# Attention as a stage of its own, and a first up projection of seven half-size products per block of 1024 tokens

## The diff under test

1. All of attention stands in front, in 12 steps of two chunks, which belong to two different sequences. Each operand (q, k, natural k, v) has its own buffer and load, three slots deep. The values' decay moves from GpSimd to ScalarE (eight activations a step), the state's decay from VectorE to GpSimd; a step that opens its sequences has the decay of q in its mask, a table of its own. PSUM holds both chunks' results, and ScalarE copies them once.
2. The first feed-forward goes in three blocks of 1024 tokens. Its up projection takes two slices of hidden columns and both halves of the tokens and the input width, and forms seven half-size products (42 matmuls) in place of 48 matmuls. VectorE adds the quadrants; two of the four are kept in SBUF (`stash`) for a second pass of `down` over the other half of the tokens.
3. w_in is no longer kept in SBUF: it is loaded again in each block, 512 KB a pair of slices, and GpSimd forms its sums and low parts. The tokens of blocks 1 and 2 are stored to HBM by attention and loaded again; VectorE forms their sums.
4. The second feed-forward keeps its form; its weights and banks lie elsewhere.

```diff
-            for j in range(NB):
-                up(j, 0)
-                up(j, 1)
-                for f in range(NF1):
-                    if f + 2 < NF1:
-                        up(j, f + 2)
-                    if j < NB - 1:
-                        n = CB * (j + 1) + f // 4
-                        if f % 4 == 0:
-                            scores(n)
-                        if f % 4 == 1:
-                            values(n)
-                            if n % NC < NC - 1:
-                                key_values(n)
...
-                    down(j, f)
+            for s in range(NS):
+                scores(s)
+                if s % NC < NC - 1:
+                    key_values(s)
+                values(s)
+
+            for blk in range(NBLK):
+                for i in range(NFP):
+                    n = NFP * blk + i
+
+                    def between():
+                        if i > 0:
+                            down(blk, 0, 2 * i - 1)
+                        elif blk > 0:
+                            down(blk - 1, 1, NF1 - 1)
+
+                    up_pair(n, between)
+                    down(blk, 0, 2 * i)
+                down(blk, 1, 0)
+                down(blk, 0, NF1 - 1)
+                for f in range(1, NF1 - 3):
+                    down(blk, 1, f)
...
+            def up(n, i, bank, a, b, first):
...
+                for k in range(2):
+                    one = slice(k * P, (k + 1) * P)
+                    hi, lo = u_hi[n % 2][:, a, one], u_lo[n % 2][:, a, one]
+                    nc.tensor.matmul(bank, hi, x_hi[:, b, k, :], start=(first and k == 0), stop=False, skip_group_check=True)
+                    nc.tensor.matmul(bank, lo, x_hi[:, b, k, :], start=False, stop=False, skip_group_check=True)
+                    done = nc.tensor.matmul(bank, hi, x_lo[:, b, k, :], start=False, stop=(k == 1), skip_group_check=True)
+                done.then_inc(part_done, 1)
...
+            def up_pair(n, between):
...
+                up(n, P1, X, A11, B11, True)
...
+                up(n, P6, Y, S2, T2, True)
+                pe.wait_ge(p1_kept, n + 1)
+                up(n, P2, X, A12, B21, False)
...
+                up(n, P5, W, S1, T1, True)
+                pe.wait_ge(h_summed, sums(n, U2))
+                up(n, P7, Y, S3, T3, False)
+                between()
+                pe.wait_ge(h_summed, sums(n, U3))
+                up(n, P4, Y, A22, T4, False)
+                pe.wait_ge(h_summed, sums(n, H22))
+                up(n, P3, W, S4, B22, False)
...
+            def values(s):
+                slot = s % SLOTS
+                pe.wait_ge(v_decayed, s + 1)
+
+                pe.wait_ge(att_copied, 2 * s)
+                for one in range(2):
+                    pe.wait_ge(masked, 2 * s + 1 + one)
```

More of the change, by code:

```diff
@@ L19 @@
 TB = 512
-NB = TOK // TB
 CB = TB // C
@@ L49, in place @@
             return nc.alloc_sbuf_tensor_at(name, [P, cols], dt, offset=at)
+        K2 = 2048
         CONST_AT = region(640)
[L53 to L65, removed]
+        WHI_AT = region(NF1 * K2)
+        WLO_AT = region(NF1 * K2)
+        RING_AT = region(4 * 7 * 1024)
+        XH_AT = region(14 * K2)
+        XL_AT = region(14 * K2)
+        STASH_AT = region(NF1 * K2)
+        E_AT = region(3 * K2)
+        GH_AT = region(3 * K2)
+        GL_AT = region(3 * K2)
+        P1_AT = region(2 * K2)
+        U2_AT = region(K2)
+        U3_AT = region(K2)
         STATS_AT = region(320)
@@ L140, in ps_y_all @@
[L140 to L154, removed]
+        wd_hi = place("wd_hi", NF1 * 512, f32r, WHI_AT)[:, :].rearrange("p (n c) -> p n c", c=512)
@@ L163, in states, with loads, kn_loads, kvs @@
-        def states(n):
-            return n - n // NC
-        X, Y, W = ps[:, 2, :], ps[:, 3, :], ps[:, 0, :]
+        def loads(s):
+            return s // SLOTS + 1
+        def kn_loads(s):
+            return len([z for z in range(s + 1) if z % SLOTS == s % SLOTS and z % NC < NC - 1])
+        def kvs(s):
+            return s - s // NC
+        def decays(s):
+            return s - s // NC
+        def stores(s):
+            return (s - CB) // SLOTS + 1
+        def up_bank(blk):
+            return 4 * (blk % 2)
@@ L241, in sums, with quads, raw_ready @@
             return 5 * u + i
+        def quads(n, i):
+            return 4 * n + i
         def after(order, slot):
             return order.index(slot) + 1
[L247 to L251, removed]
+        def raw_ready(engine, blk):
+            if blk == 0:
+                engine.wait_ge(att_copied, 2 * CB)
+            elif blk < NBLK:
+                engine.wait_ge(x_raw_in, 16 * blk)
+            else:
+                for k in range(KD):
+                    engine.wait_ge(w3_in[k], 16)
         block = ctx.enter_context(nc.Block())
@@ L293, in _ @@
+            for s in range(SLOTS):
+                load_step(s)
+            load_u(0)
+            load_wd(0)
+            load_wd(1)
+            for s in range(SLOTS, NS):
+                load_step(s)
+                if s - SLOTS >= CB:
+                    store_x(s - SLOTS)
+            load_u(1)
+            for f in range(2, 8):
+                load_wd(f)
+            for s in range(NS - SLOTS, NS):
+                store_x(s)
             sp.dma_start(gln_sb[:, :], g_ln).then_inc(gln_in, 16)
@@ new lines, in sum_u @@
+            def sum_u(n, i):
+                raw = u_raw[n % 2]
+                to, a, b, op = ((S3, A11, S1, ALU.subtract), (S1, S1, A22, ALU.add),
+                                (S2, S1, A11, ALU.subtract), (S4, A12, S2, ALU.subtract))[i]
+                if i == 0:
+                    pool.wait_ge(u_raw_in[n % 2], 16 * (n // 2 + 1))
+                else:
+                    pool.wait_ge(u_summed, 4 * n + i)
+                if n >= 2 and to == S4:
+                    pool.wait_ge(part_done, products(n - 2, P3))
+                nc.gpsimd.tensor_tensor(raw[:, to, :], raw[:, a, :], raw[:, b, :], op).then_inc(u_summed, 1)
@@ L495, in down, with scores @@
-            def down(j, f):
-                n = j * NF1 + f
-                if f == 0:
-                    if j == 0:
-                        pe.wait_ge(state_done, states(CB))
-                    else:
-                        pe.wait_ge(x2_act, 2 * j)
-                        pe.wait_ge(x2_dve, 2 * j)
-                if j == 0:
-                    pe.wait_ge(w_lo_done, down_count(f))
-                pe.wait_ge(gh_done, n + 1)
+            def scores(s):
+                slot = s % SLOTS
+                pe.wait_ge(k_in[slot], 16 * loads(s))
+                if s % NC > 0:
+                    pe.wait_ge(q_decayed, decays(s))
+                else:
+                    pe.wait_ge(q_in[slot], 16 * loads(s))
+                for one in range(2):
+                    if s > 0:
+                        pe.wait_ge(masked, 2 * s - 1 + one)
+                    q, k = q_sb[slot][:, one, :], k_sb[slot][:, one, :]
+                    for hh in range(HH):
+                        for h in (hh, HH + hh):
+                            c = slice(hh * C, hh * C + C)
+                            last = nc.tensor.matmul(ps_scores(one, h), k[rows(h), c], q[rows(h), c], start=True, stop=True)
+                    last.then_inc(scores_done, 1)
@@ new lines, in key_values @@
+            def key_values(s):
+                slot = s % SLOTS
+                pe.wait_ge(v_decayed, s + 1)
+                pe.wait_ge(kn_in[slot], 16 * kn_loads(s))
+                pe.wait_ge(state_summed, kvs(s))
+                for one in range(2):
+                    k, v = kn_sb[slot][:, one, :], v_sb[slot][:, one, :]
+                    for hh in range(HH):
+                        for h in (hh, HH + hh):
+                            c = slice(h * D, (h + 1) * D)
+                            last = nc.tensor.matmul(ps_kv[rows(h), one, hh, :], k[:, c], v[:, c], start=True, stop=True,
+                                                    skip_group_check=True)
+                last.then_inc(kv_done, 1)
@@ new lines, in values @@
+            def values(s):
+                slot = s % SLOTS
+                pe.wait_ge(v_decayed, s + 1)
+                pe.wait_ge(att_copied, 2 * s)
+                for one in range(2):
+                    pe.wait_ge(masked, 2 * s + 1 + one)
+                    for h in range(H):
+                        last = nc.tensor.matmul(ps_y(one, h), v_sb[slot][:, one, h * D:(h + 1) * D], A[s % 2][:, one, h, :],
+                                                start=(one == 0 and h % HH < 2), stop=(s % NC == 0), skip_group_check=True)
+                if s % NC > 0:
+                    pe.wait_ge(state_done, kvs(s))
+                    for one in range(2):
+                        for pair in range(2):
+                            for half in range(2):
+                                for odd in range(2):
+                                    h = HH * half + 2 * pair + odd
+                                    hh = h % HH
```

(216 more changed lines are left out.)

767 lines of the change are left out of this document (316 added, 451 removed).

## What the kernel has to compute

```python
state = gamma * state + k[t] v[t]^T          # attention with decay, per head, 64x64 state
y[t] = scale * q[t] @ state                  # -> x, 3072 x 512
h = x @ w_in                                 # first feed-forward, 512 -> 2048
g = where(h > 0, h, exp(min(h, 0)) - 1)
x2 = g @ w_out                               # 2048 -> 512
h = x2 @ w_in2                               # second feed-forward, 512 -> 1024
ln = layernorm(h * softmax(h)) * g_ln
out = ln @ w_out2                            # 1024 -> 512
```

## The kernel as it stood

| | before |
|---|---|
| median of 3 runs | 891.65 us (891.29 to 891.72) |
| profiled execution: its time | 891.52 us |
| profiled execution: its span | 889.7 us |
| granted TensorE clock, mean | 0.998 |
| PE busy | 880.3 us (99%), 4998 matmuls |
| DVE busy | 447.5 us (50%) |
| ACT busy | 327.6 us (37%) |
| POOL busy | 182.1 us (20%) |
| chain that ended last | PE 95%, DVE 3%, issue 1% |

### Profiler output for the unedited kernel

One profiled execution on the slowest core, in us unless ns is written; L12 is line 12 of the kernel. 1 busy time (PEld: TensorE's weight loads), 2 busy tenths in 40 slices (PEclk: granted clock), 3 DMA queues, 4 the chain that ended last, 5 costly groups with the idle time before them and its releaser, 6 DMA issues.

```text
span 889.7 us, 12234 instructions
## 1 busy us (share of the span) xinstructions
PE 880.3 (99%) x4998; PEld 718.4 (81%) x4998; DVE 447.5 (50%) x755; ACT 327.6 (37%) x524; POOL 182.1 (20%) x214
## 2 busy tenths in 40 slices
PE   8999999999999999999999999999999999999998
PEld 6788888888888888888888888888878888888886
DVE  4765433332333333332333233376797777777774
ACT  2654433233333333333333335553243333333332
POOL 4221102110111102110110015330334444444200
PEclk9999999999999999999999999999999999999999
DMA  9901131110301122110310021410211111111001
GB/s 346 407 26 45 48 93 50 48 49 1 122 21 48 48 65 78 48 48 1 97 46 1 1 71 48 144 47 1 71 49 47 48 48 48 48 48 48 24 25 47
DMA packets 34007, 57.81 MB, mean 65 GB/s; under 512 B 2848, under 2 KB 15392, under 8 KB 33952
## 3 DMA queue, kind: packets, MB, share of 16 engines
q1 hardware_dynamic: 33376, 56.70, 18.1%
q10 hardware_dynamic: 576, 0.33, 0.1%
HBM read 44.44 MB, written 12.58 MB: 64 GB/s over the span
## 4 chain that ended last, share of the span: by engine, by line
PE 95%; DVE 3%; issue 1%; DMA 0%; POOL 0%; ACT 0%; POOLq 0%; DVEq 0%; ACTq 0%
PE ps L508 11%; PE ps L512 10%; PE ps L486 10%; PE ps L509 10%; PE ps L487 10%; PE ps L492 10%; PE ps L609 4%; PE ps L611 4%; PE ps L610 4%; PE ps L520 4%; PE ps L522 4%; PE ps L521 4%; PE ps L440 3%; PE ps L471 3%; PE ps L595 2%; PE ps L468 1%
## 5 line engine op out<-in xcount | busy, mean ns | idle before, releaser
L734 DVE TENSOR_TENSOR g_lo<-e,g_hi 128x512 fp32r<-128x512 f32 x96 | 74.3, 774 | 168.3 <-ACT g_hi L967 168.1
L508 PE MATMUL ps<-g_hi,w_hi 128*128 128x512 f32 x384 | 154.0, 401 | 0.0
L486 PE MATMUL ps<-x_hi,w_hi 128*128 128x512 f32 x384 | 149.5, 389 | 0.7 <-ACT x_hi L924 0.7
L512 PE MATMUL ps<-g_lo,w_hi 128*128 128x512 f32 x384 | 149.9, 390 | 0.0
L509 PE MATMUL ps<-g_hi,w_lo 128*128 128x512 f32 x384 | 149.6, 390 | 0.0
L487 PE MATMUL ps<-x_hi,w_lo 128*128 128x512 f32 x384 | 149.4, 389 | 0.0
L967 ACT ACTIVATE g_hi<-e 128x512 fp32r<-128x512 f32 x96 | 60.7, 632 | 201.1 <-PE ps L512 185.2
L727 DVE SCALAR_TENSOR_TENSOR e<-e,ps 128x512 f32<-128x512 f32 x96 | 65.8, 685 | 133.6 <-ACT e L958 133.6
L355 POOL TENSOR_TENSOR tiles<-tiles,q_decay 128x512 f32<-128x512 f32 x23 | 31.1, 1354 | 385.1 <-DMA tiles<-units_dram 379.0
L956 ACT ACTIVATE e<-ps 128x512 f32<-128x512 f32 x96 | 57.3, 597 | 142.7 <-PE ps L492 141.9
L492 PE MATMUL ps<-x_lo,w_hi 128*128 128x512 f32 x384 | 102.6, 389 | 0.0
(11 more groups left out here) (84 smaller groups left out, 1177.0 us busy)
## 6 DMA issues: line engine op xcount, KB each, us to landing
tiles<-units_dram SPq DMA_DIRECT2D x46, 512.0 KB, 4.8
w_raw<-w_dram SPq DMA_DIRECT2D x32, 256.0 KB, 9.5
x_between<-x SPq DMA_DIRECT2D x24, 256.0 KB, 2.7
x_raw<-x_between SPq DMA_DIRECT2D x12, 512.0 KB, 3.6
out_dram<-y_sb SPq DMA_DIRECT2D x24, 256.0 KB, 2.0
w_raw<-w_out_dram SPq DMA_DIRECT2D x4, 512.0 KB, 4.1
w_raw<-w_in_dram SPq DMA_DIRECT2D x4, 512.0 KB, 5.6
tile<-units_dram SPq DMA_DIRECT2D x2, 512.0 KB, 10.5
```

The lines of the kernel that those rows point to most:

```text
L486: nc.tensor.matmul(bank, hi, x_hi[:, j % 2, k, :], start=(k == 0), stop=False)
L508: nc.tensor.matmul(ps[:, 4 + m, :], hi, g_hi[:, f % 2, :], start=(f == 0), stop=False)
L512: last = nc.tensor.matmul(ps[:, 4 + m, :], hi, g_lo[:, f % 2, :], start=False, stop=(f == NF1 - 1))
L734: nc.vector.tensor_tensor(g_lo[:, f % 2, :], e[:, f % 2, :], g_hi[:, f % 2, :].bitcast(f32), ALU.subtract)\
```

## Timing with the edit

Run time went down by 2.8%.

The kernel with the change takes 866.21 us (median of 4 runs, 865.88 to 867.55); the kernel before takes 891.68 us in the same comparison. The ratio is 0.9718, with a 95% interval of 0.9701 to 0.9735. That is 25.5 us less.

A forecast was written before the change was run, and what follows sets the result against it. The prediction took TensorE to bound the kernel before, busy 99% of the span. 891.65 - 32.8 for saved matmuls + 2.3 for gaps gave about 861 us, 8 times in 10 between 856 and 871 us.

The forecast's parts named there:

- the seven products: First feed-forward's up projection: 1152 to 1008 matmuls, 144 fewer at 0.228 us, 32.8 us less TensorE work.
- Attention in front: Attention moved to the front keeps its products: nothing removed from TensorE; in question was whether it runs without gaps there.
- a full block: First feed-forward before: 99.9 us without gaps, 384 matmuls taking 87.4 us and four attention chunks of 3.17 us the rest.
- a step of two chunks: Attention in front: each step of two chunks takes 6.3 us of TensorE, its other resources needing less.
- Two steps: Start of attention: two steps end at about 22.5 us, when the same work, four chunks in front, ended before.
- a lead of the DMA: Later attention steps: DMA comes near 6.5 us a step with stores, but three slots have given it a lead.
- I expect nothing of that on the path: Feed-forward: a pair takes TensorE 15 us, each other engine 8 to 10; neither they nor weight loads cost time.
- 2 to 3 us for all gaps: Allowance for gaps in attention's first steps and around the block changes: 2 to 3 us, 2.3 in the sum.
- The second feed-forward stays as it is: Second feed-forward: expected unchanged, with no term in the sum.

## Looking back

### Why the prediction was right, and what it mis-sized

The prediction was faster, 861 us with 856 to 871, and 866.2 was measured: the direction was right and the range held it, but the point was 5 us too low. The parts below add up to the difference of the profiled spans, 889.7 and 864.6 us.

**Main cause: the seven products.** Forecast: 144 matmuls of 128x512 less, 32.8 us. This is what made the kernel faster. The first feed-forward's up projection forms seven half-size products in place of eight. With one of the seven worked twice, which puts the 144 matmuls back and changes nothing else, the kernel took 895.2 us in place of 866.2, and was then 3.7 us slower than the kernel before (891.5 us in that comparison). The forecast size holds as TensorE work (0.2267 us each, 32.7 us), and 29.0 of it as time; 2.1 us of the rest are a wait at the opening that the doubled product filled.

**Attention in front: forecast to remove nothing from TensorE, it gained 6.7 us.** The forecast read 99.9 us as a full block with four chunks of attention of 3.17 us each. A block was longer, 100.5 to 101.2 us from one block's first scores to the next one's. The stretch of the first feed-forward before lasts 583.4 us, its 2268 long matmuls account for 514.2, and the rest is 3.46 us for each of the 20 chunks in it, though some of them lack a piece. A likely place for the excess is the change back: the first long matmul behind a piece of attention took 0.42 to 0.43 us in the old chain in place of 0.23, twice a chunk; no run tests it. In front, a step of two chunks takes 5.85 us where 6.3 was forecast, four pieces of 1.99 + 1.08 + 1.75 + 1.03 us. In all, attention kept TensorE busy 83.0 us before (13.8 in front and 69.2 in the blocks) and 70.5 us after, 12.5 us less. Gaps took back 7.5 us of it, as TensorE is idle that long in attention's 78.0 us, and the first scores began 1.1 us earlier than before. Two steps ended at 23.8 us where I expected 22.5. No run puts attention back alone, so the 6.7 us are a reading of the profiles.

For the late steps I had relied on a lead of the DMA. The DMA share is 1.05 to 1.07 all through attention, and one step waited until its values landed at 78.2 us. With 4.2 MB less to load, TensorE's idle time in the stretch of attention's last 23.4 us fell from 3.7 to 0.5 us, but the kernel took 865.5 us, hardly less. Which gaps are the transfers' and which the engines' is settled for those last steps only; of the middle ones, a wait of 1.3 us for the mask stood behind two sums of VectorE (3.86 us together).

**The step that failed: "I expect nothing of that on the path", for the other engines in the feed-forward.** I sized each engine's work for a pair of slices, 8 to 10 us against TensorE's 15, and took the rest for slack, with 2 to 3 us for all gaps. The averages were a little low: GpSimd's eleven operations at 0.92 us are 10.1 us a pair, and VectorE is busy 71.7 of 100 us in the middle of the first block, 10.8 us a pair; TensorE has no gap there, so in the middle of a block the step held. What I didn't size is that the two engines slow each other, and that averages don't hold at the ends of the stage. The first feed-forward took 11.5 us beyond its matmuls, 9.5 of them idle, where I allowed 2 to 3 for all gaps. At its end VectorE must form low parts of the last activations and of the second feed-forward's weights, while GpSimd scales the last weights and forms the low parts of the second one's tokens; VectorE is busy 28.9 of 30 us there, 128x1024 operations take up to 2.91 us in place of 1.22, and TensorE waits 2.0 and 3.8 us. With that scaling and those low parts of GpSimd cut to single columns and VectorE's work left whole, most of those operations took 1.22 us, both waits were gone and the kernel took 860.2 us in place of 866.2.

The Trainium skill states a mechanism in "SBUF — State Buffer", section "SBUF: two separate sides": a VectorE operation with two SBUF inputs and a GpSimd operation that reads SBUF need the same pair of ports, and whichever starts first blocks the other for the whole instruction. The trace agrees as to which operations slow down: VectorE's 128x512 sums with one input in PSUM take 0.67 to 0.69 us all through the first feed-forward, and so does its activation with a PSUM input, while the activation with both inputs in SBUF takes 0.69 to 1.29 us, a mean of 1.00 to 1.05. That the block lasts for a whole instruction no run here isolates. By groups of instructions (busy us, mean ns):

```profile
L882 DVE SCALAR_TENSOR_TENSOR stash<-e,stash 128x512 f32<-128x512 f32 x48 | 47.9, 998 | 19.4 <-ACT e L1140 18.4
...
L882 DVE SCALAR_TENSOR_TENSOR e<-e,p 128x512 f32<-128x512 f32 x24 | 25.2, 1048 | 4.7 <-ACT e L1140 3.8
...
L882 DVE SCALAR_TENSOR_TENSOR e<-e,ps 128x512 f32<-128x512 f32 x24 | 16.5, 687 | 46.5 <-ACT e L1140 46.5
```

**The opening of the first feed-forward: 3.5 us of waits, more than the 2 to 3 us allowed for all gaps.** ScalarE's first copy stood 3.1 us behind attention's last store, and TensorE 2.0 us behind ScalarE. With ScalarE's wait for that store moved to the first write that needs it, the kernel took 864.0 us, 2.2 less. This and the 5.8 us at the end are nearly all of the 9.5 us.

**"The second feed-forward stays as it is": 2.8 us more.** This step of the forecast failed too. The stage's work stayed, but it opened behind the 3.8 us wait with the clock at its lower level (granted clock 0.50), and 13 matmuls ran 0.43 us apart in place of 0.23. With the wait gone in the run with less GpSimd work, the stretch was 283.2 us again, as before.

Together: -32.7 - 6.7 + 11.5 + 2.8 = -25.1 us. The forecast of -30.5 us came near partly by luck: an unforeseen gain of 6.7 us covered half of 14.3 us of new waits and slow matmuls, of which I had allowed 2.3.

### What to carry to other kernels

Where TensorE has no gap, count its instructions and price them by their spacing in the chain of waits; 144 matmuls at 0.227 us each held here. Measure the period of a block from one start to the next, and not from a window of about its length. Then size the stretches in which one stage hands over to the next by themselves, not by a stage's mean: look for the stretch in which the other engines do both stages' work. When work is moved to GpSimd, price it twice, once for GpSimd and once for VectorE's operations that read both inputs from SBUF beside it; operations with one input in PSUM were spared.

### What the runs showed of the hardware

- A 128x1024 VectorE operation on two SBUF inputs took 1.22, 1.75 or 2.91 us, according to how much GpSimd worked at the same time; a 128x512 one 0.69, 1.23 or 2.38 us. The slowing goes both ways: seven GpSimd operations of 128x256 took 9.37 us at the end of the last block, 1.34 us each, where others of the same shape took 0.73 us with VectorE out of the way.
- Small f32 matmuls placed between long ones cost more than among themselves: inside the blocks a chunk of attention took 3.46 us of TensorE on average, though some chunks lack a piece, and in a stage of its own a full chunk took 2.93 us, half a step of 5.85.
- Short waits of TensorE, in a stretch in which it was otherwise busy, could bring the clock's lower level, and not each time: behind a wait of 2.0 us the granted clock stayed at 1.00, behind the next one, of 3.8 us, it was 0.50 for 5.5 us, which cost 2.6 us on top of the wait. In the run with one product worked twice the same two waits brought it for 3.1 us, and in the run with ScalarE's wait moved the lower clock came behind a wait of 2.1 us (granted clock 0.52 for 3.5 us).
